# Token transposes drawn forward, and the pieces of a stacked weight dealt out anew between ScalarE and VectorE

## What was changed

Five things are moved. The first two token transposes go into the tail of the attention ahead of the last value product (`drain(0)` at period 2), the third stands where the first two were (`drain(1)`), the order of the first eight jobs is another one, so that the jobs that need the last heads (batch 3) come later, and the banks used in turn are five instead of six; which jobs ScalarE copies is a list. The value share of the first load, `share(1, 0)`, stands ahead of the first `share_transposes`. Of the eight pieces of the stacked weight, VectorE copied four (1, 3, 5, 7) and now copies two (1, 7); ScalarE copied four and pieces 3 and 5 come on top. ScalarE's silu of the second hidden tile moves behind the high halves of the first tile and piece 6. And the first output matmul waits for the high part of the first hidden tile alone; the low part is waited for only ahead of the third matmul. The amount of arithmetic is the same.

```diff
@@ -655,7 +655,7 @@
         def pair(at):
             for t in range(NTILE):
                 if (at.pair, t) == (NPAIR, 6):
-                    drain()
+                    drain(1)
                 for j in range(3):
                     job(at, JOBS.index(("main", t, j)))
                     if at.pair < NPAIR:
@@ -666,6 +666,8 @@
                     if (t, j) in EXTRA:
                         job(at, JOBS.index((EXTRA[t, j], t, j)))
                     if j == 1:
+                        if (at.pair, t) == (NPAIR, 2):
+                            drain(0)
                         for back in (0, 1):
                             if t + NTILE * back in PV:
                                 weighted(at, back, *PV[t + NTILE * back])
@@ -1014,7 +1016,7 @@
 
 
     banks = mem.banks
-    NTB = 6
+    NTB = 5
     lt_soon, lt_late = banks[:, 6, 0:P * len(SOON)], banks[:, 7, 0:SQ - P * len(SOON)]
     l_ps = banks[:, 4:6, :].rearrange("p a n -> p (a n)")[:, 0:NI * P]
     z_soon, z_late, s_ps = banks[:, 1], banks[:, 2], banks[:, 3]
@@ -1033,7 +1035,19 @@
     z_step = sem("z_step")
     z_ready, z_out, s_ready = sem("z_ready"), sem("z_out"), sem("s_ready")
 
-    xt_jobs = [[(b, i)] for i in range(NF) for b in range(B)] + [[(0, NF), (1, NF)], [(2, NF), (3, NF)]]
+    xt_jobs = [[(0, 0)], [(1, 0)], [(2, 0)], [(0, 1)], [(1, 1)], [(3, 0)], [(2, 1)], [(3, 1)]] + [
+        [(b, i)] for i in range(2, NF) for b in range(B)] + [[(0, NF), (1, NF)], [(2, NF), (3, NF)]]
+    XT_BY_ACT = (0, 1, 2, 5, 6, 8, 10, 12, 14, 16)
+
+    def xt_by_act(n):
+        return n in XT_BY_ACT
+
+    def xt_count(n):
+
+        return sum(xt_by_act(m) == xt_by_act(n) for m in range(n + 1))
+
+    def xt_copied(pe, n):
+        pe.wait_ge(xt_out_a if xt_by_act(n) else xt_out_v, xt_count(n))
 
     def rows_of(i):
         return P if i < NF else TAIL
@@ -1048,7 +1062,7 @@
         return xt[i % 2] if i < NF else xt_tail
 
     def jobs_of(i):
-        return range(B * i, B * i + B) if i < NF else range(B * NF, B * NF + 2)
+        return [n for n, job in enumerate(xt_jobs) if job[0][1] == i]
 
     def slots_sync(sp):
         for r, tile in ((0, NF - 2), (2, NF - 1), (1, NF)):
@@ -1059,16 +1073,16 @@
         sp.wait_ge(slots_done, 1)
         sp.dma_start(w1_next[2][:, 3, :], mem.w1_v[7, :, 2, :]).then_inc(w1_in[2], 16)
 
-    FIRST_JOBS = 2
+    FIRST_JOBS = (range(0, 2), range(2, 3))
 
     def token_transposes(pe, n):
         i = xt_jobs[n][0][1]
         rows = rows_of(i)
         if n >= NTB:
-            pe.wait_ge(xt_out_v if n % 2 else xt_out_a, (n - NTB) // 2 + 1)
-        elif n == B - 1:
+            xt_copied(pe, n - NTB)
+        if (B - 1, 0) in xt_jobs[n]:
             pe.wait_ge(att.out_by_dve, att.normalised("O0"))
-        elif n == NTB - 1:
+        elif (B - 1, NF) in xt_jobs[n]:
             pe.wait_ge(att.out_by_dve, att.normalised("O1"))
         for m, (b, _) in enumerate(xt_jobs[n]):
             for c in range(KT):
@@ -1077,8 +1091,8 @@
                                            ident[0:rows, 0:rows])
         last.then_inc(xt_ready, 1)
 
-    def drain_tensor(pe):
-        for n in range(FIRST_JOBS):
+    def drain_tensor(pe, part):
+        for n in FIRST_JOBS[part]:
             token_transposes(pe, n)
 
     def slots_tensor(pe):
@@ -1086,9 +1100,11 @@
         def logits(i):
             if i == 0:
                 pe.wait_ge(small_in, 32)
-            done = (jobs_of(i)[-1] + 1) // 2
-            pe.wait_ge(xt_out_a, done)
-            pe.wait_ge(xt_out_v, done)
+                pe.wait_ge(att.out_by_dve, att.normalised("O1"))
+            for by_act in (True, False):
+                mine = [n for n in jobs_of(i) if xt_by_act(n) == by_act]
+                if mine:
+                    xt_copied(pe, mine[-1])
             rows = rows_of(i)
             for c in range(KT):
                 for b in range(B):
@@ -1097,9 +1113,10 @@
                                             start=(c == 0), stop=(c == KT - 1), tile_position=(0, 32 * b))
             last.then_inc(lt_step, 1)
 
-        for n in range(FIRST_JOBS, B):
+        for n in range(FIRST_JOBS[1].stop, 2 * B):
             token_transposes(pe, n)
-        for i in range(1, NI):
+        logits(0)
+        for i in range(2, NI):
             for n in jobs_of(i):
                 token_transposes(pe, n)
             logits(i - 1)
@@ -1166,7 +1183,7 @@
                     banks[:, n % NTB, 0:rows * KT * count].rearrange("p (b c t) -> p c b t", b=count, c=KT))
 
     def slots_scalar(act):
-        for n in range(0, len(xt_jobs), 2):
+        for n in XT_BY_ACT:
             xt_job_out(act, nc.scalar.copy, n).then_inc(xt_out_a, 1)
         act.wait_ge(peak_done, 1)
         nc.scalar.activation(exp_t[:, 0:P * len(SOON)], lt_soon, ACT.Exp, bias=minus_peak[:, 0:1],
@@ -1212,8 +1229,9 @@
                                     ALU.mult).then_inc(peak_done, 1)
             return nc.vector.tensor_scalar(peak_by[:, part, :], row_group[:], peak[:, part:part + 1], None, ALU.mult)
 
-        for n in range(1, B * NF, 2):
-            xt_job_out(dve, nc.vector.tensor_copy, n).then_inc(xt_out_v, 1)
+        for n in range(B * NF):
+            if not xt_by_act(n):
+                xt_job_out(dve, nc.vector.tensor_copy, n).then_inc(xt_out_v, 1)
         peak_of(0, lt_soon, len(SOON))
         xt_job_out(dve, nc.vector.tensor_copy, B * NF + 1).then_inc(xt_out_v, 1)
         peak_of(1, lt_late, NI).then_inc(peak_spread, 1)
@@ -1414,9 +1432,12 @@
 
         return slice(0, P) if k == 4 else slice(0, QW)
 
+    PIECES_BY_DVE = (1, 7)
+
     def pieces_out(k):
 
-        return (k + 1) // 2, k // 2 + 1
+        by_dve = sum(n in PIECES_BY_DVE for n in range(k + 1))
+        return by_dve, k + 1 - by_dve
 
     o_rows = out.rearrange("(b s) d -> b s d", b=B)
 
@@ -1471,7 +1492,7 @@
 
     @block.tensor
     def _(pe):
-        att.tensor(pe, lambda: drain_tensor(pe))
+        att.tensor(pe, lambda part: drain_tensor(pe, part))
         slots_tensor(pe)
 
         def keep_clock():
@@ -1570,7 +1591,11 @@
             if j == 0:
                 pe.wait_ge(share_lo, m + 1)
             if k >= 2:
-                pe.wait_ge(wl_out_v if k % 2 else wl_out_a, k // 2)
+                by_dve, by_act = pieces_out(k - 2)
+                if k - 2 in PIECES_BY_DVE:
+                    pe.wait_ge(wl_out_v, by_dve)
+                else:
+                    pe.wait_ge(wl_out_a, by_act)
             cols = cols_of(k)
             stacked_matmuls(tb3[:, k % 2, cols], j, m, cols).then_inc(wl_ready, 1)
 
@@ -1611,8 +1636,8 @@
         share(0, 1)
         share(0, 2)
         share(0, 3)
+        share(1, 0)
         share_transposes(pe, 0)
-        share(1, 0)
         share_transposes(pe, 1)
         stack_share(0)
         stack_share(1)
@@ -1632,7 +1657,7 @@
         pe.wait_ge(share_lo, 3)
         stacked_matmuls(banks[:, 5, 0:QW - P], 0, 1, slice(P, QW)).then_inc(wl_ready_rest, 1)
         stack_share(5)
-        pe.wait_ge(wl_out_a, 3)
+        pe.wait_ge(wl_out_a, pieces_out(4)[1])
         value(0, 0)
         stack_share(6)
         pe.wait_ge(wl_out_rest, 1)
@@ -1653,9 +1678,10 @@
                 if k_of(n, f):
                     pe.wait_ge(lo_done, NFT * n + f + 1)
                 else:
-                    pe.wait_ge(first_lo, 1)
+                    pe.wait_ge(first_hi, 1)
                 for t in range(tiles_of(n)):
                     if k_of(n, f) == 0 and t >= 2:
+                        pe.wait_ge(hi_done, 1)
                         pe.wait_ge(lo_done, 1)
                         by_dve, by_act = pieces_out(4 + t)
                         pe.wait_ge(wl_out_v, by_dve)
@@ -1665,6 +1691,8 @@
                         pe.wait_ge(y_out_v if t % 2 else y_out_a, 2 * (n - 1) + t // 2 + 1)
                     cols = slice(P * t, P * t + P)
                     for x, (a, w) in enumerate(((h_hi, wo_hi), (h_hi, wo_lo), (h_lo, wo_hi))):
+                        if k_of(n, f) == 0 and x == 2 and t == 0:
+                            pe.wait_ge(first_lo, 1)
                         last = nc.tensor.matmul(y_ps[:, t, :], a[:, f % 3, cols], w[:, f, :],
                                                 start=(f == 0 and x == 0), stop=(f == NFT - 1 and x == 2))
                     if f == NFT - 1:
@@ -1732,8 +1760,9 @@
         shares_out(act, 3)
         shares_out(act, 4)
         high_half(1)
+        share_out(3)
         share_out(4)
-        gate_silu(1)
+        share_out(5)
 
         def halves_free(n, f):
 
@@ -1768,6 +1797,7 @@
                         act.wait_ge(ready, 1)
                         nc.scalar.copy(h_hi[:, 0, cols], hid2[:, 0, cols]).then_inc(done, 1)
                     share_out(6)
+                    gate_silu(1)
                 else:
                     act.wait_ge(hid_done, k + 1)
                     halves_free(n, f)
@@ -1879,11 +1909,9 @@
         share_out(1)
         prescale(3)
         prescale(4)
-        share_out(3)
         low_half(1)
```

(1 more changed line is left out.)

## The program it belongs to

```python
# attention: 4 batches x 8 heads, 1152 keys, queries pooled in pairs -> 576, head_dim 64
q_pool = q.reshape(B, H, S // 2, 2, D).mean(axis=3)
attn = softmax(scale * q_pool @ k^T)
x = (attn @ v)                       # -> 2304 tokens x 512

# soft mixture, 8 experts x 4 slots
logits = x @ phi                     # 2304 x 32
d = softmax(logits, over tokens);  slot_input = d.T @ x
slot_out[e] = relu(slot_input[e] @ w1[e]) @ w2[e]
x = softmax(logits, over slots) @ slot_out

# gated block
xn = x / rms(x) * rms_g
out = (silu(xn @ w_gate) * (xn @ w_val)) @ w_out     # 512 -> 1536 -> 512
```

## Baseline

| | |
|---|---|
| time of the profiled execution | 791.8 us |
| its span | 789.9 us |
| TensorE busy in the span | 776.1 us (98%) |
| VectorE, ScalarE, GpSimd busy | 469.4, 461.5, 187.6 us |
| granted TensorE clock | 9 (full) in all 40 slices |
| chain that ended last | PE 94%, DMA 3%, DVE 1%, issue 1% |
| 532 to 543 us (tail of the attention, first token transposes) | PE busy 9.76 of 11 us |
| 543 to 561 us (logits, slot sums) | PE busy 17.67 of 18 us, DMA 315 GB/s |
| 577 to 593.5 us (second group of experts) | DMA 413 GB/s |
| 593.5 to 603 us, 603 to 615 us | PE busy 7.61 of 9.5 and 11.11 of 12 us, DMA 416 and 394 GB/s |
| 615 to 790 us (output loop) | PE busy 170.8 of 175 us |

### Profiler output for the unedited kernel

The page is one execution under the profiler, slowest core; times in us unless marked ns, Lnnn a source line. Parts: engine busy times, 40 slices in busy tenths (PEclk is TensorE's granted clock), DMA queues, the critical chain, the costliest instruction groups (busy, mean ns, idle before and its releaser), DMA issues.

```text
span 789.9 us, 16123 instructions
## 1 busy us (share of the span) xinstructions
PE 776.1 (98%) x5247; PEld 581.4 (74%) x5247; DVE 469.4 (59%) x909; ACT 461.5 (58%) x875; POOL 187.6 (24%) x249
## 2 busy tenths in 40 slices
PE   8999999999999999999999999999998999999998
PEld 7777777787777777777777777767333888888886
DVE  5766667666676766766667666664514645454443
ACT  4776666776666767677676766663104644343433
POOL 5351422514225143151331512000000650000000
PEclk9999999999999999999999999999999999999999
DMA  8529856383463744637447344939999101010111
GB/s 223 137 68 264 234 130 136 87 197 84 125 149 78 191 90 120 157 77 184 93 116 166 76 117 101 347 111 367 316 411 408 66 1 54 0 54 7 48 42 39
DMA packets 77958, 112.01 MB, mean 142 GB/s; under 512 B 45408, under 2 KB 47456, under 8 KB 76384
## 3 DMA queue, kind: packets, MB, share of 16 engines
q1 hardware_dynamic: 77760, 111.24, 49.4%
q10 hardware_dynamic: 160, 0.26, 0.1%
HBM read 71.37 MB, written 4.72 MB: 96 GB/s over the span
## 4 chain that ended last, share of the span: by engine, by line
PE 94%; DMA 3%; DVE 1%; issue 1%; ACT 0%; SPq 0%; DVEq 0%; ACTq 0%
PE banks L521 24%; PE banks L584 21%; PE banks L617 20%; PE banks L1668 19%; DMA weights<-in_moe_w 2%; PE banks L1588 2%; PE banks L1592 2%; PE banks L1553 1%; PE banks L1076 1%; PE banks L1514 1%; DMA q_in<-in_q 1%; PE banks L1116 1%; PE banks L1095 1%; PE banks L651 1%; PE banks L1562 0%
## 5 line engine op out<-in xcount | busy, mean ns | idle before, releaser
L584 PE MATMUL banks<-k_stack,q_stack 128*128 128x384 f32 x960 | 275.8, 377 | 2.1 <-DVE q_stack L801 1.6
L772 ACT COPY pt<-banks 128x384 f32<-128x384 f32 x288 | 138.2, 480 | 152.7 <-PE banks L521 152.6
L521 PE MATMUL banks<-ident,probs 128*128 128x128 f32 x1296 | 219.5, 278 | 0.4 <-ACT probs L744 0.3
L521 PEld LDWEIGHTS banks<-ident,probs 128*128 128x128 f32 x1296 | 156.5, 140 | 67.8 <-issue 41.9
L744 ACT ACTIVATE probs<-banks,neg_max 128x1152 f32<-128x1152 f32 x144 | 175.9, 1222 | 7.4 <-DVE neg_max L841 3.0
L617 PE MATMUL banks<-pt,v_in 128*64 128x320 f32 (+1 forms) x1152 | 167.3, 417 | 0.9 <-ACT o_t L759 0.9
L584 PEld LDWEIGHTS banks<-k_stack,q_stack 128*128 128x128 f32 x960 | 148.3, 192 | 2.9 <-issue 2.0
L837 DVE TENSOR_REDUCE row_max<-banks 128x1 f32<-128x384 f32 x144 | 80.1, 556 | 117.0 <-PE banks L584 115.5
L830 DVE TENSOR_REDUCE row_max<-banks 128x1 f32<-128x768 f32 x144 | 136.6, 948 | 2.8 <-PE banks L584 2.2
L617 PEld LDWEIGHTS banks<-pt,v_in 128*64 128x64 f32 x1152 | 72.0, 136 | 58.1 <-issue 25.8
L353 POOL TENSOR_TENSOR k_hi<-k_lo,one 128x512 fp32r<-128x512 f32 (+1 forms) x45 | 37.2, 826 | 280.4 <-ACT k_lo L690 262.6
(11 more groups left out here) (196 smaller groups left out, 672.4 us busy)
## 6 DMA issues: line engine op xcount, KB each, us to landing
weights<-in_moe_w SPq DMA_DIRECT2D x7, 2048.0 KB, 11.6
v_in<-in_v SPq DMA_DIRECT2D x16, 576.0 KB, 4.0
k_in<-in_k SPq DMA_DIRECT2D x30, 288.0 KB, 4.9
k_stack<-k_hi SPq DMA_DIRECT2D x30, 288.0 KB, 3.6
k_stack<-k_lo SPq DMA_DIRECT2D x30, 288.0 KB, 3.4
q_in<-in_q SPq DMA_DIRECT2D x14, 512.0 KB, 5.2
slots_of_four<-in_moe_w SPq DMA_DIRECT2D x12, 512.0 KB, 12.8
q_stack<-q_hi SPq DMA_DIRECT2D x30, 144.0 KB, 3.3
```

The lines of the kernel that those rows point to most:

```text
L521: last = nc.tensor.transpose(tbank[:, bank, cols], src, ident[0:rows, 0:rows])
L584: last = nc.tensor.matmul(scores[:, bank, 0:CH], q_stack[at.par][:, h, order, cols], k_stack[at.par][:, h, keys], start=(x == 0), stop=(x ...
L772: nc.scalar.copy(pt_out(at, e), pt_from(at, e)).then_inc(out_by_act, 1)
```

## Forecast, written ahead of the run

TensorE's own order and one stream of loads were taken to bind, with the output loop's length unchanged. The terms 1.0 - 0.2 + 1.1 = 1.9 us less gave 789.3 us, range 787.4 to 791.0.

## On the chip

The edit hardly moved the run time (-0.22%).

The changed kernel takes 789.56 us (median of 22 runs, 787.35 to 790.75) against 791.32 us before (22 runs). The ratio is 0.9978, with a 95% interval of 0.9971 to 0.9985: 1.7 us less, 0.22%, within half a per cent and clear of no change.

What follows compares the result with a forecast made beforehand.

Steps and rivals of the forecast that it cites:

- The front: Around the last value product: token transposes fill 0.94 us of idle time, other jobs a 0.31 us wait; 1.1 us gained.
- The stream of expert weights lets it through: Expert weight loads: their stream begins behind releases by the logits and slot sums, so 1.0 of 1.1 us passes.
- The value share ahead of the transposes: Before the share transposes: first value load lands at about 602.9, making them wait; 0.2 us lost instead of 0.8 gained.
- The pieces: Before the output loop: pieces 3 and 5 on ScalarE, high part alone, 1.2 us earlier; second silu returns 0.1; 1.1 net.
- The other side: Whole kernel over 0.5% faster: early value load, both copies in full, 1.1 + 0.8 + 2.2 = 4.1 us, 787.1 us; chance 0.08.

## Afterwards

### Why the prediction was right

The forecast was 1.9 us less, 1.0 from the token transposes drawn forward, 0.2 lost by the value share and 1.1 from the copies of the stacked pieces; 1.7 us less was measured (ratio 0.9978, 0.9971 to 0.9985). The main cause is two shifts of about 1 us each, both of which reach the output loop. The first is TensorE's eight token transposes moved into idle time. In the trace the first expert matmul comes 26.67 us behind the start of the last value product instead of 27.72. The second is VectorE's copies taken out of the way of the value share's low half and the first hidden product: the first stacked matmul to the first output matmul takes 9.27 us instead of 10.26. The times of each part alone, 0.6 us less (between 1.3 less and 0.2 more) for the front and 0.5 us less (between 1.5 less and 0.6 more) for the copies, fit 1 us each but don't show either by themselves; the stage lengths do, together with two kernels that had extra work put in at the same spots. The loop behind kept its length, as forecast: from the first output matmul to the end it is 175.1 us before and 175.2 after. From the product to the end the two traces differ by 2.4 us, more than the 1.7 timed, in part because the last expert weights landed 1.44 us sooner (58.91 us behind the product against 60.35) where their releases came 1.05 us sooner.

**The front, forecast 1.1 us.** TensorE's idle 0.94 us ahead of the last value product were filled and the 0.31 us of the next wait vanished; of that 1.25 us, 1.05 us arrived at the experts. With the token transposes drawn forward and nothing else it is 1.06 us. The step held.

**The stream of expert weights lets it through, forecast 1.0 of the 1.1 us.** This was the doubtful step, since the loads that land last are in flight for 15 us and more at some 413 GB/s (577 to 593.5 us). The Trainium skill ("DMA: Bandwidth & Descriptors", section "Specifications") gives the fabric that the loads cross a ceiling of 435 GB/s; the 413 GB/s agrees with a stream that is all but full. A stream that is full from the start would swallow the shift. But before, it was not full there: 315 GB/s from 543 to 561 us, while its queue waited for releases by the logits and the slot sums (11.2 us for one by the logits), and so a shift of the releases can shift its end. With 24 more transposes at the front (2.6 us in the trace) the kernel took 2.7 us more (1.7 to 3.6). The step held, but within what the runs resolve: the same program lands its last expert weights 60.35, 61.42 and 61.05 us behind the start of the value product, and the four traces with the transposes drawn forward 58.61 to 59.41 us. The two groups don't overlap, so the shift is not swallowed; but on average it is 1.9 us sooner for releases that are 1.05 us sooner. The times don't confirm the larger figure (0.6 us, at most 1.3, for the drawing forward alone), so the size of this term, 1.0 us, is not pinned down in its own direction, and what decides the pace of the stream from run to run was not settled.

**The value share ahead of the transposes, forecast a loss of 0.2 us instead of a gain of 0.8.** The share was put ahead of the share transposes, where TensorE stood 0.93 us for VectorE. When its load lands is set by the stream, as read from the spacing of the landings: the first value load was forecast 1.89 us behind the fourth gate load, and came 1.86 us behind it (598.55 to 600.41). The idle time stayed idle: 1.01 us for the load in place of 0.93 us for VectorE. The size of the loss isn't one number. The transposes can start 0.74 us behind the start of VectorE's first scaled shares (602.04 to 602.78 before). By that they were ready at 600.34 in the changed kernel, and the load came 0.07 us later. The two batches of transposes then ran together in one piece, and the stacked matmuls began 1.63 us behind the start of the pair instead of 1.79 us: 0.09 us gained in all. In another execution with the same order the load came 0.58 us after the transposes could have started, and the stacked matmuls began at 602.10 where the old order would have given 599.89 + 1.79 = 601.68: 0.42 us lost. That is between +0.1 and −0.4 us, on average the 0.2 us forecast; but that figure was not worked out from rows, and two executions whose loads land 0.5 us apart don't confirm it, so its size is luck and only the absence of a gain of 0.8 us is shown. Without the move the kernel gained 1.9 us against 1.7 us, no difference that the intervals show.

**The pieces, forecast 1.2 us less 0.1 given back.** VectorE no longer copies pieces 3 and 5, and the first output matmul waits for the high part alone. In the trace it is 0.99 us, with 0.91 us left by the third hidden tile (15.82 us behind the first stacked matmul against 16.73). The term was right in kind and 0.2 us too large. It splits unevenly, which the forecast did not see. The copy of piece 3 was the costly one: before, TensorE stood 0.85 us for the low half, and from the second gate matmul to the stacked matmul behind that half it is 1.70 us before (609.98 to 611.68) and 1.00 us after (607.47 to 608.47), so 0.70 us, more than the copy's own 0.56 us, because the copy had also waited 0.27 us for its own input while the low half's was there (610.60 to 610.87; up to that gate matmul nothing changes, 5.41 and 5.43 us from the first stacked matmul). From there to the first output matmul it is 3.15 us before and 2.84 us after, 0.31 us, for piece 5, the silu and the high part together, of which the last is 0.09 us: with everything changed but the first output matmul waiting for the low part again, that much came back, and 0.03 us of it remained two hidden tiles later. That VectorE's stretch ahead of the low half is on the path was shown by three more copies there: 1.40 us in, 1.39 us more to the first output matmul, 2.1 us (1.1 to 3.0) in the time.

**The other side.** The forecast's way to more than 0.5% needed the value load in time and both copies in full. The load wasn't, and of the 0.56 us of piece 5 at most some 0.2 us came through (0.31 less 0.09, with the silu's move in it). Its sum also put 2.2 us for both copies in full, which no row bears out: two copies of 0.56 us are 1.12 us.

### What to carry to other kernels

Before moving work into an idle gap, ask what that work itself waits for: here the gap was 0.93 us, and the input of what was moved in landed at its end, which the even spacing of the loads in one stream (1.89 us each) told beforehand. A copy costs most where the same engine must do something next that another engine waits for; give away that one first, and don't count the copies by their number. And when the expected gain is as small as the scatter of the runs, measure stages between two marks close by on either side of the edit, and put in a dose several times as large to see whether a shift reaches the end.

### What the runs showed of the hardware

A stream of loads that is released at the same moments, to 0.02 us, landed up to 1.1 us apart: with the issue of the last four expert loads begun 43.47 and 43.46 us behind the start of the value product in two kernels that are one program up to there, they had landed at 60.35 and 61.42 us. Issuing those four took the queue 3.09 us in the first and 3.62 us in the second, so the queue was already behind before the last of them was out. In the four kernels with the token transposes drawn forward the same issue took 2.28, 2.71, 3.25 and 3.37 us, and the weights landed 58.61, 58.91, 59.33 and 59.41 us behind the product, in the same order; why the queue lags in one execution and not in another is not shown. The way from the product to the first expert matmul repeated to 0.02 us meanwhile (27.72 and 27.70 us). Counted from the start of the span, though, both landed at the same moment (593.47 and 593.46 us), since the product itself had started at 533.12 in one and 532.04 in the other; whether the two scatters cancel by more than chance, these traces can't say. So a trace of one execution is no measure of a change in front of it.

Eight share transposes in one go and one share ahead of them took TensorE 1.63 us to the next matmul, in both traces with that order; the same work in the order transposes, share, transposes took 1.78 or 1.79 us in the five traces where the share had no wait. The order alone made 0.16 us.
